# Key rows between two roots, and the running sums of signs taken by pairs, in a fused attention and expert kernel

### What is the reference?

```python
B, H, S, D = q.shape                     # 4, 8, 768, 48
mag = np.sqrt(a_re * a_re + a_im * a_im)
scale = np.minimum(mag, 0.999) / (mag + 1e-06)
a_re_n, a_im_n = (a_re * scale, a_im * scale)
for t in range(S):
    ar, ai = (a_re_n[:, :, t, :, None], a_im_n[:, :, t, :, None])
    new_re = ar * S_re - ai * S_im
    new_im = ar * S_im + ai * S_re
    kv = np.einsum('bhd,bhe->bhde', k[:, :, t], v[:, :, t])
    S_re, S_im = (new_re + kv, new_im)
    y[:, :, t] = np.einsum('bhd,bhde->bhe', q[:, :, t], S_re)
...
a = x @ w_a
b = x @ w_b
x = a * b @ w_out
...
xe = x[mask]                             # per expert
h = np.maximum(xe @ w1[e], 0.0)
ye = h @ w2[e]
```

### Which lines change?

There are four edits.

1. On ACT, `roots` is split. `root` takes the logarithm and the root; the first two key copies follow, then the square, and only then `root_inverse` takes `w0`. DVE's `over_root` now waits for the new semaphore `inverted`. The same order is used in the prologue, without key copies there.
2. In the prologue DVE copies the first two groups of key rows of unit 0 instead of ACT (`by_vector`, `first_rows_out`).
3. POOL adds neighbouring chunks of the signs into `pf` (`pair_flips`), for unit t+2 in stage t behind `sums`, and twice at its start for units 0 and 1. PE's `phases` then needs three matmuls for the signs instead of five, and waits for `flips_paired`.
4. The two `spare_late` calls between and behind the key rows of stages are gone.

```diff
+        pf = of_arena(2 * DH).bitcast(BF16).rearrange("p (h c d) -> p h c d", h=2, d=DH)
...
+        by_vector = lambda kind, u, f: u == 0 and (kind == "r" or (kind == "k" and f < 2))
...
+            def root(u):
+                act.wait_ge(s["summed"], u + 1)
+                step(act.activation(lg, m2, ACT.Ln, bias=bias[:, 0:1]))
+                settle()
+                step(act.activation(s0, lg, ACT.Exp, scale=0.5))
+
+            def root_inverse():
+                act.activation(w0, lg, ACT.Exp, scale=-0.5).then_inc(s["inverted"], 1)
...
-                act.activation(flip[u % 2][:, :], side, ACT.Copy, bias=-1.0)
+                act.activation(flip[u % 2][:, :], side, ACT.Copy, bias=-1.0).then_inc(s["flipped"], 1)
...
-            rows_out("k", KT[0], 0, 0)
             settle()
             step(act.activation(s0, lg, ACT.Exp, scale=0.5))
             act.activation(w0, lg, ACT.Exp, scale=-0.5)
-            rows_out("k", KT[0], 0, 1)
             root_squared(1)
...
-                    roots(t + 2)
+                    root(t + 2)
                 if live(t + 1):
                     for f in both:
                         rows_out("k", KT[(t + 1) % 2], t + 1, f)
                 if live(t + 2):
                     root_squared(t + 2)
+                    root_inverse()
...
+            def pair_flips(u):
+                F = by_chunk(flip[u % 2][:, :])
+                if u == 0:
+                    pool.wait_ge(s["side_set"], 1)
+                else:
+                    pool.wait_ge(s["flipped"], u)
+                    pool.wait_ge(s["turned"], fill_no["phase", u - 1, 1] + 1)
+                pool.tensor_tensor(pf, F[:, :, 0:4:2], F[:, :, 1:4:2], ALU.add).then_inc(s["flips_paired"], 1)
...
+            for u in both:
+                pair_flips(u)
             for t in STAGES[2:]:
                 if live(t + 1):
                     half_sums(t + 1)
                 if live(t + 2):
                     pool.wait_ge(s["updated"], update_no(t, 4))
                     sums(t + 2)
+                    pair_flips(t + 2)
...
+                dve.wait_ge(s["inverted"], u - 1)
                 parts_done.append(step(tt(c0, c0, w0, ALU.mult)))
...
             first_rotate(Qr, raw["q"], 1)
+            for f in both:
+                first_rows_out(f, "k")
             magnitude(1)
-            dve.wait_ge(s["r_copied"], 4)
+            dve.wait_ge(s["r_copied"], 6)
...
-                for c in range(NC - 1):
-                    pe.matmul(out[:, c + 1:NC], tri_b[:, 1, :], F[:, h, c:c + 1].to_broadcast([P, NC - 1 - c, DH]), start=False, stop=False)
+                pe.matmul(out[:, 1:NC:2], ones_b, F[:, h, 0:NC - 1:2], start=False, stop=False)
+                pe.matmul(out[:, 2:6], ones_b, pf[:, h, 0:1].to_broadcast([P, 4, DH]), start=False, stop=False)
+                pe.matmul(out[:, 4:6], ones_b, pf[:, h, 1:2].to_broadcast([P, 2, DH]), start=False, stop=False)
...
                 if A2:
+                    pe.wait_ge(s["flips_paired"], t + 2)
                     pe.wait_ge(s["phase_in"], t + 2)
...
                     for f in range(4):
-                        if f == 2:
-                            spare_late(t, 1)
                         rows("k", t + 1, f)
-                    spare_late(t, 1)
```

More of the change, by code:

```diff
@@ L179, in attention @@
             squared rooted z_done h_done angle n_done cs_done turn_out r_twice r_wide y_out act_step
-            summed phase_set den_done r_done half_done phase_in phi_done rotated updated evacuated states dve_step
+            flipped flips_paired summed inverted phase_set den_done r_done half_done phase_in phi_done rotated updated evacuated states dve_step
             scored last_out turned inc_done y_filled tri_set zeros_set zeros_out
@@ L204, in attention @@
         fill_no = {f: n for n, f in enumerate(fill_order)}
+        by_vector = lambda kind, u, f: u == 0 and (kind == "r" or (kind == "k" and f < 2))
         turn_outs, count = [], 0
-        for kind, u, _ in fill_order:
-            count += kind != "phase" and (kind, u) != ("r", 0)
+        for kind, u, f in fill_order:
+            count += kind != "phase" and not by_vector(kind, u, f)
             turn_outs.append(count)
@@ L597, in less_squared, with over_root @@
                 parts_done.append(step(tt(c0, m2, s2, ALU.subtract)))
-            def over_root():
+            def over_root(u):
                 settle(parts_done[-1])
+                dve.wait_ge(s["inverted"], u - 1)
                 parts_done.append(step(tt(c0, c0, w0, ALU.mult)))
@@ L667, in first_rotate, with first_rows_out @@
                 tt(dst[:, n], by_token(src[0][:, :])[:, n, None, :].to_broadcast([P, NC, 2, DH]), cs[:, n], ALU.mult).then_inc(first_of("rotated", h), 1)
-            def first_rows_out(f):
+            def first_rows_out(f, name="r"):
                 h, c = divmod(3 * f, NC)
-                n = fill_no["r", 0, f]
+                n = fill_no[name, 0, f]
                 dve.wait_ge(s["turned"], n + 1)
-                dve.tensor_copy(RT[0][0:R2, h, c * P:(c + 3) * P], turn[0:R2, n % 2, 0:3 * P]).then_inc(s["r_copied"], 1)
+                dve.tensor_copy((RT if name == "r" else KT)[0][0:R2, h, c * P:(c + 3) * P], turn[0:R2, n % 2, 0:3 * P]).then_inc(s["r_copied"], 1)
             def first_keys(u):
@@ L868, in _ @@
                 if A1:
-                    over_root()
+                    over_root(t + 2)
                 if L:
@@ L882, in bank_free @@
                         pe.wait_ge(s["phi_done_0" if (u, f) == (0, 0) else "phi_done"], u + 1)
-                    elif (kind, u) == ("r", 0):
-                        pe.wait_ge(s["r_copied"], f + 1)
+                    elif by_vector(kind, u, f):
+                        pe.wait_ge(s["r_copied"], f + (1 if kind == "r" else 5))
                     else:
@@ L924, in phases @@
                 ones = tri[:, 1, :]
+                ones_b = tri_b[:, 1, :]
                 pe.matmul(out, upto, S[:, h], start=True, stop=False)
                 pe.matmul(out, tri_b[:, 0, :], F[:, h], start=False, stop=False)
-                for c in range(NC - 1):
-                    pe.matmul(out[:, c + 1:NC], tri_b[:, 1, :], F[:, h, c:c + 1].to_broadcast([P, NC - 1 - c, DH]), start=False, stop=False)
+                pe.matmul(out[:, 1:NC:2], ones_b, F[:, h, 0:NC - 1:2], start=False, stop=False)
+                pe.matmul(out[:, 2:6], ones_b, pf[:, h, 0:1].to_broadcast([P, 4, DH]), start=False, stop=False)
+                pe.matmul(out[:, 4:6], ones_b, pf[:, h, 1:2].to_broadcast([P, 2, DH]), start=False, stop=False)
                 pe.matmul(out[:, 1:NC:2], ones, S[:, h, 0:NC - 1:2], start=False, stop=False)
@@ L996, in _ @@
             spare_early(-1, 30)
+            pe.wait_ge(s["flips_paired"], 1)
             pe.wait_ge(s["phase_in_0"], 1)
@@ L1013, in _ @@
                 pe.wait_ge(s["turn_out"], turn_outs[fill_no["q", 0, 2 * h + 1]])
+                if h == 0:
+                    pe.wait_ge(s["r_copied"], 6)
                 scores(0, 0, (h,))
```

### Where does the old version spend its time?

The page is one execution under the profiler, slowest core; times in us unless marked ns, Lnnn a source line. Parts: engine busy times, 40 slices in busy tenths (PEclk is TensorE's granted clock), DMA queues, the critical chain, the costliest instruction groups (busy, mean ns, idle before and its releaser), DMA issues.

```text
span 1292.3 us, 28947 instructions
## 1 busy us (share of the span) xinstructions
PE 1242.2 (96%) x12184; PEld 1083.9 (84%) x12184; DVE 690.4 (53%) x1008; ACT 657.9 (51%) x1236; POOL 206.0 (16%) x192
## 2 busy tenths in 40 slices
PE   6999999999999999999999999999998999999997
PEld 5888888888888888888888888888887899999996
DVE  6899999999899986421112111121123543334442
ACT  8888888888888855122221222212222444334443
POOL 1000010000000000112331423314233111111111
PEclk9999999999999999999999999999998999999998
DMA  7125666565556345100020200000003333344443
GB/s 140 39 57 161 187 196 189 159 173 160 155 164 200 122 142 191 64 25 1 7 43 1 50 1 7 19 1 25 1 7 109 90 123 109 129 141 138 138 144 119
DMA packets 198691, 126.86 MB, mean 98 GB/s; under 512 B 159388, under 2 KB 178627, under 8 KB 198576
## 3 DMA queue, kind: packets, MB, share of 16 engines
q1 hardware_dynamic: 192656, 115.43, 30.7%
q0 software_dynamic: 4352, 9.47, 2.0%
q10 hardware_dynamic: 1568, 0.30, 0.1%
HBM read 73.04 MB, written 53.70 MB: 98 GB/s over the span
## 4 chain that ended last, share of the span: by engine, by line
PE 57%; DMA 2%; issue 1%; POOL 0%; SPq 0%; DVE 0%; ACT 0%; POOLq 0%; ACTq 0%
PE m_a L1605 12%; PE m_x L1619 12%; PE m_b L1605 12%; PE e_y L1752 10%; PE e_h L1743 9%; PE m_tr L1640 1%; PE e_tr L1713 1%; DMA meta_scratch<-meta,pos 1%; DMA xe<-xs_scratch 1%; PE m_tr L1626 1%; PE m_tr L1633 1%; PE m_a L1650 0%; DMA xs_scratch<-x2s,pos 0%; POOL xs_scratch L1398 0%; POOL meta_scratch L1403 0%
## 5 line engine op out<-in xcount | busy, mean ns | idle before, releaser
L1511 DVE TENSOR_TENSOR pr<-asb,m_b 128x512 f32<-128x512 f32 x72 | 49.5, 688 | 333.7 <-ACT asb L1321 333.7
L1321 ACT COPY asb<-m_a 128x512 f32<-128x512 f32 x72 | 42.2, 586 | 345.2 <-PE m_b L1605 345.2
L948 PEld LDWEIGHTS score<-QK 96*64 96x64 f32 x5376 | 170.3, 138 | 23.7 <-issue 10.2
L948 PE MATMUL score<-QK 96*64 96x32 f32 x5376 | 182.6, 224 | 7.5 <-issue 4.0
L1410 POOL TENSOR_TENSOR pl<-pr,ph 128x512 fp32r<-128x512 f32 x71 | 91.6, 1290 | 332.3 <-ACT ph L1327 332.3
L709 DVE TENSOR_TENSOR QK<-QK,E 96x1536 f32<-96x1536 f32 x75 | 131.1, 1748 | 10.0 <-PE score L948 10.0
L1574 DVE SCALAR_TENSOR_TENSOR hl<-e_h,hh 128x512 fp32r<-128x512 f32 x64 | 44.3, 692 | 148.1 <-ACT hh L1364 148.1
L1743 PE MATMUL e_h<-xeh,early 128*128 128x512 f32 x384 | 119.8, 390 | 0.2 <-DVE xel L1565 0.2
L908 PE MATMUL turn<-msk,arena 128*96 128x128 f32 x576 | 86.0, 284 | 16.2 <-ACT QK L389 12.5
L1619 PE MATMUL m_x<-ph,WH 128*128 128x512 f32 x216 | 88.3, 409 | 0.6 <-POOL pl L1410 0.6
L1752 PE MATMUL e_y<-w2h,hh 128*128 128x384 f32 x256 | 87.0, 340 | 0.0
(11 more groups left out here) (254 smaller groups left out, 2831.0 us busy)
## 6 DMA issues: line engine op xcount, KB each, us to landing
xs_scratch<-zeros SPq DMA_DIRECT2D x12, 3072.0 KB, 11.7
raw<-w SPq DMA_DIRECT2D x19, 1536.0 KB, 6.8
xe<-xs_scratch SPq DMA_DIRECT2D x8, 768.0 KB
arena<-a_re SPq DMA_DIRECT2D x32, 144.0 KB, 2.8
arena<-k SPq DMA_DIRECT2D x32, 144.0 KB, 2.7
arena<-q SPq DMA_DIRECT2D x32, 144.0 KB, 3.2
vB<-v SPq DMA_DIRECT2D x64, 72.0 KB, 2.8
x_scratch<-y_sb SPq DMA_DIRECT2D x32, 144.0 KB, 3.1
```

Source lines behind the costliest of these rows:

```text
L948: last = pe.matmul(score[n % 2][CH * g:CH * g + CH, a * HALF:(a + 1) * HALF], KT[i][0:R2, h, c * CH:(c + 1) * CH], x, start=True, stop=True)
L1321: act.copy(asb[:, n % 2, :], ap_[n % 2][:, 0:TW]).then_inc(s["a_out"], 1)
L1511: dve.tensor_tensor(pr[:, n % 2, :], asb[:, n % 2, :], bp_[n % 2][:, 0:TW], ALU.mult).then_inc(s["prod_done"], 1)
```

### How long did it take before?

| what | value |
|---|---|
| median of 3 runs | 1292.26 us (1291.62 to 1296.01) |
| the profiled execution's own time | 1294.17 us |
| its span, first to last instruction | 1292.3 us |
| PE busy | 1242.2 us, 96% |
| DVE busy | 690.4 us, 53% |
| ACT busy | 657.9 us, 51% |
| POOL busy | 206.0 us, 16% |
| mean granted TensorE clock | 0.991 |

### What was expected?

A normal stage was taken as bound by DVE's work plus its waits. Gains of 4.4 + 0.25 + 0.3 + 0.6 - 0.2 = 5.35, plus 3.95 for stalls, made 9.3 us off 1292.3: forecast 1283.0, range 1280.8 to 1288.0.

### What happened to the run time?

Run time went down by 0.5%.

The changed kernel takes **1289.25 us** (median of 20 runs, 1286.69 to 1293.26); the kernel before took 1295.95 us in 20 runs beside it (1291.62 to 1311.19). The ratio is 0.995, 95% interval 0.9939 to 0.9961: faster by 6.7 us. The forecast of 1283.0 is 6.25 us too low, and 1289.25 lies outside the range of 1280.8 to 1288.0. The kernel did get faster, by 6.7 us where 9.3 were forecast.

The account below looks back on a forecast made before the run.

Parts of the forecast that it names:

- The stalls: Stages 8 to 10: PE's waits for late instruction packets vanish as instructions per stage fall from 1047 to 1032; 3.95 us.
- the stalls would have stayed: Rival: PE's stalls stay or appear as often elsewhere, giving 1286.9 us; chance 0.15.
- The stage: Stages 1 to 13: moving the inverse root and dropping fillers ends each stage 0.34 us earlier, 4.4 us together.
- The step up to scores(6): Late in a normal stage: PE's scores(6) starts 0.06 us behind DVE's update, at 171.78 instead of 172.12, 0.34 us earlier.
- Stage 0: First stage: 0.25 us from earlier scores(6), and 0.3 us from shorter sign sums that DVE waited for.
- the price of POOL's addition: POOL's adding of sign pairs beside DVE: no cost in stages, 0.2 us once for both prologue additions.
- Prologue: Before stage 0: two key copies moved to DVE let ACT's square and the first update come 0.6 us earlier.
- Fillers: Two per stage at PE's key rows, 0.39 us: the first cost nothing, the second was counted in the stage's 0.34.
- with fewer of them the clock may fall oftener: Side remark under the slower rival: PE idles more of each stage without fillers, perhaps lowering its clock; no size given.
- The baseline: Time gains were subtracted from: the profiled span of 1292.3 us, taken as within 0.1 of the runs' median, 1292.26.

Follow-up runs that it names:

- e1: Kernel before with only the inverse root moved behind the first two key copies and the square in the stages, fillers kept: 1291.98 us, ratio 0.998.
- e12: The kernel before once more, unchanged, for a second profile: one run, 1297.35 us.
- e3: Kernel before with only the sign sums by pairs and POOL's addition: 1295.54 us, ratio 0.9999.
- e2: Kernel before without the two fillers per stage, all else kept: 1291.0 us, ratio 0.9965.
- e5: Kernel before with 64 semaphore increments at the start of PE's program, count per stage unchanged: ratio 0.9999.
- e6: Changed kernel with 160 semaphore increments at the start of PE's program: 1332.15 us, ratio 1.0262 against the kernel before.
- e10: Changed kernel with the fourth score copy made by DVE before its last update, instead of by ACT: 1292.2 us, ratio 0.9966 against the kernel before.
- e8: Changed kernel with ACT's fourth score copy moved between the two pairs of query copies: 1289.12 us, ratio 0.993 against the kernel before.
- e13: Changed kernel with POOL's addition for unit 1 moved behind its half sums of stage 0: 1288.46 us, ratio 0.995 against the kernel before.
- e7: Changed kernel with both fillers per stage put back: 1290.28 us, ratio 0.9945 against the kernel before.
- e14: e13 with both fillers per stage put back: 1287.81 us, ratio 0.9944 against the kernel before.
- e16: e10 with both fillers per stage put back: 1291.65 us, ratio 0.9969 against the kernel before.
- e0: Changed kernel as control, with only a register masked ahead of SyncE's last waits: 1288.05 us, ratio 0.9938 against the kernel before.
- e9: Changed kernel with 13 more fillers in the prologue where PE waited: 1290.38 us, ratio 0.9959 against the kernel before.
- e11: Changed kernel with the edits of e9 and e10 together: 1295.75 us, ratio 0.9993 against the kernel before.
- e15: The changed kernel again, for a third profile and more runs: 1288.91 us, ratio 0.9957 against the kernel before.

### Why was the prediction right and wrong, point by point?

**The stalls (3.95 forecast, 3.95 found).** Right, and the surest part: stalls stay with the count per stage (e1, e12), leave with eight instructions fewer (e3, e2), move three stages with 64 more ahead (e5), and fill ten stages with 160 (e6). The medians don't show the 3.95 by itself (e3). The Trainium skill ("Runtime: NRT & Kernel Launch", section Instruction fetch mechanics) says that fetching hides behind the issue of instructions. By that the stalls would have stayed, at 1286.9. The measurement decides: here it doesn't hide while 3072 KB of zeros are written.

The traces also show the late packet. DMA queues in the kernel before, in the 9 us behind the issue of the zeros, in stage 7 (245.05:254.05) and in the stalled stage 8 (274.01:283.01), then in stage 8 from 283.01 to 286. A row has packets, MB and packet time as a share of the 16 engines' time, which can pass 100%; q8 carries the instructions, q1 the zeros among others:

```profile
q1 hardware_dynamic: 2997, 3.33, 103.3%
q8 instruction: 1, 0.02, 1.0%
```

```profile
q1 hardware_dynamic: 3033, 3.41, 105.4%
```

```profile
q1 hardware_dynamic: 55, 0.12, 11.3%
q8 instruction: 1, 0.02, 2.0%
```

and PE behind it:

```profile
286.32 0.30 PE L948 MATMUL score<-QK 96*64 96x32 f32 x3 [1.22 <-issue]
```

In stage 7 one packet comes while the zeros are written. In stage 8 none does: after 271.41 the next starts at 283.93, when the zeros are nearly through, and PE goes on at 286.32. It is the same in every profile. Of the 216 writes of zeros in 18 profiles, 184 have a packet in the first 8.9 us, and no wait of PE on "issue" near them. The 27 with such a wait have none, and 5 have neither. In the 27 the last packet started 2.6 to 4.3 us ahead of the write. So the late packet is seen in every case, though no kernel with the write moved away was run. One reading of the prediction was wrong without harm: the twelve writes stand in stages 2 to 13, not 1 to 12.

**The stage (0.34 forecast, 0.28 found; 13 x 0.06 = 0.8 us).** The step up to scores(6) is right: 171.21, 0.05 behind the update. The step that failed is "the last update, the query rows, their copies and scores(0) follow one from the other, so the stage ends 0.34 earlier". The copies also stand behind ACT's four score copies, a row of the old trace that I had not read, and these made them start 0.08 later than the rows of PE alone would have (e10). With a score copy out of the way the query copies come 0.35 earlier than before the change, as forecast. But e8 and e10 each lost this again elsewhere, so no run shows a stage of 28.61.

**Stage 0 (0.25 + 0.3 forecast, 0.20 found).** DVE waited 1.77 us for the phases instead of 2.06, and the stage still gained only 0.20, since DVE lost 0.36 at L712 earlier on. The step that failed is the price of POOL's addition: I took 0.2 for the two in the prologue. The second alone cost 1.31 - 0.95 = 0.36, and itself took 1.05 instead of 0.55. With it moved, 0.55 is what is gained (e13: 29.25 to 28.70), and that is 0.25 + 0.3. The Trainium skill ("SBUF — State Buffer", section Who interferes with whom) has this rule, and the trace agrees: the addition starts at 31.94 beside L702, which keeps its 0.96, and ends only 0.40 after L702 has ended; L712, which starts at 32.51, then takes 0.36 longer. All three read two operands from SBUF. I had cited it, and used it for the stages, where the addition falls beside L673 and L763, which read PSUM, at no cost (0.56 us for the addition, and DVE is busy for 27.95 us per stage with it as in e1 without it); but I didn't place the addition of the prologue on the timeline, where it lands on the product of stage 0.

**Prologue (0.6 forecast, 0.60 found).** The square starts at 26.81, forecast 26.80, and the first update at 31.63 instead of 32.23. No run tried this edit by itself.

**Fillers (nothing).** Right for the time of a stage in the new order (e7, e1). My sentence that with fewer of them the clock may fall oftener may have more in it than I gave it. Of the profiles with both fillers (before, e1, e3, e5, e7, e12, e14, e16) none has a half-clock stretch in stages 1 to 14 outside a stall; the nine without (after, e0, e2, e8, e9, e10, e11, e13, e15) have ten together, 1.1 us and more each. But six of the ten are those of e10 and e11, where a copy was moved as well. The mean clock of e16 against e10 (0.9892 and 0.9863) points the same way; that of the others doesn't: with fillers it is 0.9912 in e7 and 0.9916 in e14, without them 0.9914 in e2 and e8 and 0.992 in e13. No pair of medians shows it either (e7 and e14 against e8 and e13). So it stays open, and is worth less than 1 us if it is so.

**The baseline.** This is the largest error: of the 6.25 us, 2.6 are missing gain (9.3 - 6.7), and 3.65 are the base that the gain was taken from, 1292.3 where 20 runs gave 1295.95. The step that failed is letting the profiled span stand for the median of the runs. I wrote that the median of the three runs, 1292.26, "stands within 0.1 of the span", and let the span stand for it. But the own time is the span plus 1.8, in both kernels, and the three runs shown were lucky, 1291.62 and 1292.26 being the two fastest of the 20. After's median lies 2.3 above its profiled execution. What is the same in every profile can't make this difference. Half-clock stretches can: seven of the seventeen profiled executions (e6 aside) have one between 22 and 39 us that makes the start or stage 0 1.1 to 4.2 us longer (in e15 3.2), the others none, whatever the kernel and whatever PE did before (e9). In after's 20 runs the five with a mean clock of 0.992 or more took 1287.35 us on average, and the seven with 0.989 or less 1290.47. The part from stage 15 on takes 821.4 to 826.1 us in the same profiles, which I didn't follow up.

The sum of the miss: 0.8 for the stage, 0.15 for stage 0, 1.07 for the half clock in stage 2, 0.1 for the rest, 1.83 from span to own time and 2.32 from there to the median make 6.27, against 6.25. Of the gain itself, 9.3 forecast and 7.2 in the span, 1.07 of the 2.1 missing is that one stretch.

### What carries over to other kernels?

Before an edit is priced, put each instruction that it adds on the timeline, the first ones of the prologue too, and look what runs on the neighbour engine there; and for each step of a chain list everything that stands ahead of it on its engine, not only its last input. Count instructions per loop pass against the 256 of a packet: where the remainder moves a fetch into a DMA burst, the engine stalls for as many passes as the drift leaves it there, and a few instructions more or less at the start move this. Never set a forecast on a median of three with a profiled span: take the profiled pair, add what the own time adds, and allow for the clock.

### What did the runs show of the hardware?

- A packet of PE's instructions that comes due in the wrong place of a write of 3072 KB starts 9.0 to 9.9 us after the write's issue, and PE waits up to 1.7 us for it (e6). The stage is 0.6 to 2.6 us longer, the dearer ones with a half-clock stretch in them (before, e1, e5, e12). The count of instructions moves the place (e5: three stages earlier). With a small drift it holds for ten stages (e6).
- Half-clock stretches of 3.4 or 6.8 us (10.2 in e11, 23.9 in e6) come in some executions and not in others of the same kernel. One of 3.4 costs 1.1 to 1.2 us in a normal stage, and the worst stage 0, with 10.2 us at half clock in it, 4.2.
- Moving one copy of 0.33 us from ACT to DVE, which had as much idle time, took the mean clock of 12 runs from 0.990 to 0.986, and put a half-clock stretch 25 us into every fourth stage (e10); with the same copy moved, e11 had 0.986 again. Why it is every fourth stays open.
- With 64 semaphore increments ahead of it PE's first matmul came 10.7 us after the start, with 160 of them 25.4 us: 0.16 us each. Since it waits 7.5 us for its input anyway, the first update was only 3.1 and 17.2 us late.
- POOL's addition of two SBUF operands met two DVE instructions with two SBUF operands in a row: the first kept its 0.96 us, the addition took 0.5 more and the second 0.36 more (after). A shorter DVE instruction took 0.27 more beside it (e13). Beside DVE instructions that read one operand from PSUM it took 0.56, and they as long as without it (after, stage 4).
